# Masks and cap turned by the same six matmuls, GpSimd's waits joined to VectorE's tables, another ramp and another order in the router

### Which function is being tuned?

```python
# attention: q, k, v (2, 8, 768, 64), 16 centroids for each head
q_assign = argmax(q_n @ c_n.T); k_assign = argmax(k_n @ c_n.T)      # over clusters
scores = where(q_assign == k_assign, q @ k.T / sqrt(D), -1e9)
attn = exp(scores - max(scores)); attn /= sum(attn) + 1e-9
x = (attn @ v) reshaped to (1536, 512)
# experts: 8, 512 -> 1024 -> 512
logits = x @ w_gate; e = argmax(logits)
gate = softmax(logits)[e]
x = gate * (relu(x @ w1[e]) @ w2[e])
# last network: 512 -> 2048 -> 512
h = x @ w_in
out = (h * tanh(softplus(h))) @ w_out
```

### What does the change do?

The cap table moves into `natm`, which grows from 3C to 5C columns (C is 16), and from the second head on one set of six matmuls turns the caps of head h and the masks of head h+1 (`both_turn`). The factor of the masks moves from the turning matrix to ScalarE's copy. VectorE makes the one-hot tables before the last row maxima. GpSimd's split of q and k waits for the cap table instead of the cap's copy, and each first-expert chunk waits for a row of x (high part) and for the similarity tables (low part). The ramp has fewer filler transposes, the second head's similarities two maxima later, and ScalarE's table load later. In the router the last head's rows are added before the choice, ScalarE scales them before its exponential, one table is left out, VectorE makes one low chunk, the split of the first x block comes before the row tables, TensorE reads the first expert's end early and runs that expert in a loop of its own, and one early gather less is made.

```diff
             def split(m):
...
-                    pool.wait_ge(cap_in, m - 2)
+                    pool.wait_ge(nat_cap, m - 2)
...
             def first_weights(c):
+                head = c + 4
+                pool.wait_ge(x_ready, head)
                 pool.wait_ge(w0_loaded[c % STAGES], 16 * (c // STAGES + 1))
...
                 pool.wait_ge(w0_hi, c + 1)
+                pool.wait_ge(sim_chain, 4 * (head + 2) + 3)
                 nc.gpsimd.tensor_tensor(w_lo[0][:, c, :], stage[:, c % STAGES, :], w_hi[0][:, c, :].bitcast(F32),
                                         ALU.subtract).then_inc(w_ready, 1)
...
-            FETCHED = NTT + 2
+            FETCHED = NTT + 1
...
             fetch(4)
+            pool.wait_ge(w_ready, CHUNKS + 1)
+            pool.wait_ge(low_by_v, 1)
+            pool.sem_inc(w_ready, 1)
             for q in range(1, E + 1):
-                for c in range(1 if q == 1 else 0, CHUNKS):
+                for c in range(2 if q == 1 else 0, CHUNKS):
...
-            nc.scalar.preload_act_table_set("natural_log_exp_and_others")
             act.wait_ge(kq_loaded[0], 16)
             nc.scalar.copy(k1[0][:], zkq[0][:]).then_inc(zero_hi, 1)
...
             nc.scalar.copy(k1[1][:], zkq[1][:]).then_inc(hi_first, 1)
+            nc.scalar.preload_act_table_set("natural_log_exp_and_others")
...
-            act.wait_ge(lg_shift, B)
-            nc.scalar.activation(lg_exp[:], lg_exp[:], ACT.Exp).then_inc(lg_exped, 1)
             act.wait_ge(norm_chain, 4 * NH)
             act.wait_ge(out_taken, NH)
             for t in range(T):
                 ins = nc.scalar.mul(x[:, (B - 1) * T + t, DM - D:DM], fix[:, t, :], rden[:, t:t + 1])
             ins.then_inc(x_ready, 1)
+            act.wait_ge(lg_shift, B)
+            nc.scalar.activation(lg_exp[:], lg_exp[:], ACT.Exp).then_inc(lg_exped, 1)
...
             def cap_evict(h):
-                dve.wait_ge(cap_full, h + 1)
+                dve.wait_ge(mask_full, h + 2)
                 nc.vector.tensor_copy(q1[h % QB][D:D + C, :].rearrange("p (a c) -> p a c", a=2),
-                                      ps_w[0][0:C, :, 0:HALF]).then_inc(cap_in, 1)
+                                      ps_w[1][4 * C:5 * C, :, 0:HALF]).then_inc(cap_in, 1)
...
+                if turn_m:
+                    sim_hot(m)
                 if turn_n:
                     row_maxima(n, 5)
                     cap(n)
                 if group_of(i) is not None:
                     lg_take(group_of(i))
-                if turn_m:
-                    sim_hot(m)
...
             last_logits()
+            last_rows()
             choose(1, range(5))
...
-            last_rows()
             step(nc.vector.tensor_tensor(seen[:], seen[:], hot[:], ALU.subtract))
...
+            dve.wait_ge(w_hi_done, 2)
+            nc.vector.tensor_tensor(w_lo[1][:, 1, :], stage[:, 1, :], w_hi[1][:, 1, :].bitcast(F32),
+                                    ALU.subtract).then_inc(low_by_v, 1)
             nc.vector.memset(offs[:, 0:1], 0.0)
...
+            split_x(1, 1)
             step(nc.vector.tensor_reduce(gap_min[:], begun[:], AX.X, ALU.min))
...
-            split_x(1, 1)
             dve.wait_ge(gate_full, 1)
...
+            def both_turn(h):
+                pe.wait_ge(nat_cap, h + 1)
+                if h + 1 < NH:
+                    pe.wait_ge(nat_m, h + 2)
+                if group_of(h - 1) is not None:
+                    pe.wait_ge(lg_taken, group_of(h - 1) + 1)
+                turn(ps_w[1], natm[(h + 1) % 2], 5 * C, ident_r[:]).then_inc(mask_full, 1)
...
                 for j in range(T):
-                    if j == 3:
+                    if j == T - 1:
                         similarities(1)
                     if j >= 3:
-                        keep_busy(4, ps_w[1][:, 1, :])
+                        keep_busy(2, ps_w[1][:, 1, :])
                         pe.wait_ge(max_taken, j - 2)
                     maxima(0, j)
-                keep_busy(24, ps_w[1][:, 1, :])
+                keep_busy(14, ps_w[1][:, 1, :])
...
                 if now:
-                    cap_turn(i)
-                if turn_n:
-                    mask_turn(n)
+                    both_turn(i)
...
-            keep_busy(18, ps_s[:, 1, :])
+            pe.wait_ge(table_ready, 1)
+            first_end = pe.value_load(table[0:1, 1:2], min_val=1, max_val=BLOCKS - 2)
+            keep_busy(9, ps_s[:, 1, :])
             pe.wait_ge(gate_ready, 1)
...
-            keep_busy(6, ps_s[:, 1, :])
+            keep_busy(4, ps_s[:, 1, :])
...
-            over_blocks(pe, block_pe)
+            with pe.Fori(0, first_end) as g:
+                block_pe(g, 0, 0)
+            expert_blocks(pe, block_pe, 1, 1, 0)
+            with pe.Fori(1, E // 2) as ep:
+                for par in range(2):
+                    expert_blocks(pe, block_pe, ep * 2 + par, par, ep)
```

More of the change, by code:

```diff
@@ L87, in build @@
         lg_exp = sb("lg_exp", [P, NTT, E])
-        lg_eq = sb("lg_eq", [P, T, E])
         lg_id = sb("lg_id", [P, T, E])
@@ L136, in build @@
         ident_r = ab("ident_r", [P, P], F32R)
-        ident_b = ab("ident_b", [P, P], F32R)
         cen = ab("cen", [P, 2, D])
@@ L147, in build @@
         k1 = [ab(f"k1_{i}", [P, S], F32R) for i in range(QB)]
-        natm = [ab(f"natm{i}", [P, T, 3 * C], F32R) for i in range(2)]
-        nat_v = ab("nat_v", [P, T, C], F32R)
+        natm = [ab(f"natm{i}", [P, T, 5 * C], F32R) for i in range(2)]
         v1 = [ab(f"v1_{i}", [P, T, D + 2]) for i in range(3)]
@@ L324, in build @@
         lane_done = sem("lane_done")
+        low_by_v = sem("low_by_v")
         tok_full = sem("tok_full")
@@ L706, in _ @@
             nc.scalar.copy(k1[1][:], zkq[1][:]).then_inc(hi_first, 1)
+            nc.scalar.preload_act_table_set("natural_log_exp_and_others")
             def q_mask(n):
                 act.wait_ge(mask_full, n + 1)
-                nc.scalar.copy(q1[n % QB][D:D + C, :].rearrange("p (a c) -> p a c", a=2),
-                               ps_w[1][0:C, :, 0:HALF]).then_inc(qmask_in, 1)
+                nc.scalar.mul(q1[n % QB][D:D + C, :].rearrange("p (a c) -> p a c", a=2),
+                              ps_w[1][0:C, :, 0:HALF], -BIG).then_inc(qmask_in, 1)
             def save_o(h):
@@ L890, in _ @@
             for i in range(2):
-                nc.vector.tensor_scalar(natm[i][:], ident[:, 0:3 * C].unsqueeze(1).to_broadcast([P, T, 3 * C]),
+                nc.vector.tensor_scalar(natm[i][:], ident[:, 0:5 * C].unsqueeze(1).to_broadcast([P, T, 5 * C]),
                                         0.0, None, ALU.mult)
-            nc.vector.tensor_copy(ident_r[:], ident[:])
-            nc.vector.tensor_scalar(ident_b[:], ident[:], -BIG, None, ALU.mult).then_inc(cen_ready, 1)
+            nc.vector.tensor_copy(ident_r[:], ident[:]).then_inc(cen_ready, 1)
             dve.wait_ge(cen_loaded, 32)
@@ L949, in sim_hot @@
                                         ALU.not_equal)
-                nc.vector.tensor_tensor(natm[m % 2][:, :, 2 * C:], mid(iota[:], T), last(sim_mn[:, T:], C),
+                nc.vector.tensor_tensor(natm[m % 2][:, :, 2 * C:3 * C], mid(iota[:], T), last(sim_mn[:, T:], C),
                                         ALU.is_equal).then_inc(nat_m, 1)
             def cap_evict(h):
-                dve.wait_ge(cap_full, h + 1)
+                dve.wait_ge(mask_full, h + 2)
                 nc.vector.tensor_copy(q1[h % QB][D:D + C, :].rearrange("p (a c) -> p a c", a=2),
-                                      ps_w[0][0:C, :, 0:HALF]).then_inc(cap_in, 1)
+                                      ps_w[1][4 * C:5 * C, :, 0:HALF]).then_inc(cap_in, 1)
             def k_mask(n):
                 dve.wait_ge(mask_full, n + 1)
-                nc.vector.tensor_scalar(k1[n % QB][D:D + C, :].rearrange("p (a c) -> p a c", a=2),
-                                        ps_w[1][2 * C:3 * C, :, 0:HALF], -1.0 / BIG, None,
-                                        ALU.mult).then_inc(kmask_in, 1)
+                nc.vector.tensor_copy(k1[n % QB][D:D + C, :].rearrange("p (a c) -> p a c", a=2),
+                                      ps_w[1][2 * C:3 * C, :, 0:HALF]).then_inc(kmask_in, 1)
             def row_maxima(n, j):
@@ L973, in cap @@
                 dve.wait_ge(cap_chain, 2 * n + 2)
-                nc.vector.scalar_tensor_tensor(nat_v[:], natm[n % 2][:, :, 0:C].bitcast(F32), -BIG,
+                nc.vector.scalar_tensor_tensor(natm[(n + 1) % 2][:, :, 4 * C:], natm[n % 2][:, :, 0:C].bitcast(F32), -BIG,
                                                last(row_cap[:], C), ALU.mult, ALU.subtract).then_inc(nat_cap, 1)
@@ L1088, in choose @@
                     elif part == 1:
-                        nc.vector.tensor_tensor(lg_exp[:, bt, :], mine, last(lg_mx[:, bt], E), ALU.subtract
-                                                ).then_inc(lg_shift, 1)
-                        step(nc.vector.tensor_tensor(lg_eq[:], mine, last(lg_mx[:, bt], E), ALU.is_ge))
```

(20 more changed lines are left out.)

### What did one profiled run look like?

One profiled execution on the slowest core, in us unless ns is written; L12 is line 12 of the kernel. 1 busy time (PEld: TensorE's weight loads), 2 busy tenths in 40 slices (PEclk: granted clock), 3 DMA queues, 4 the chain that ended last, 5 costly groups with the idle time before them and its releaser, 6 DMA issues. The chain is left out here.

```text
span 823.2 us, 12236 instructions
## 1 busy us (share of the span) xinstructions
PE 795.1 (97%) x4186; PEld 648.8 (79%) x4187; DVE 589.1 (72%) x1059; ACT 339.3 (41%) x511; POOL 406.9 (49%) x300
## 2 busy tenths in 40 slices
PE   7999999999999999999999999989999999999996
PEld 7777776767767767787888888888998998998994
DVE  5676777787876758553544544569998888989884
ACT  3244433333333433124444323074654555554552
POOL 3453456555553001899999779165333322422422
PEclk9999999999999999999999999999999999999998
DMA  6523444333312031677888667370000000100100
GB/s 158 122 57 78 122 109 126 99 103 84 103 38 58 10 122 46 218 249 264 255 266 259 213 217 244 110 232 1 2 1 27 14 0 1 39 1 1 39 1 38
DMA packets 51567, 84.93 MB, mean 103 GB/s; under 512 B 17088, under 2 KB 23232, under 8 KB 51520
## 3 DMA queue, kind: packets, MB, share of 16 engines
q1 hardware_dynamic: 33184, 37.20, 15.8%
q10 hardware_dynamic: 15856, 39.00, 15.3%
q0 software_dynamic: 2480, 8.13, 2.8%
HBM read 60.51 MB, written 10.49 MB: 86 GB/s over the span
## 5 line engine op out<-in xcount | busy, mean ns | idle before, releaser
L626 POOL TENSOR_TENSOR w_lo<-stage,w_hi 128x1024 fp32r<-128x1024 f32 x72 | 171.7, 2416 | 60.5 <-ACT w_hi L817 31.9
L682 POOL TENSOR_TENSOR g_lo<-t_g,g_hi 128x384 fp32r<-128x384 f32 x64 | 69.7, 1090 | 178.4 <-ACT g_hi L856 178.4
L1359 PE MATMUL ps_o<-probs,v 128*65 128x384 f32 x384 | 139.8, 486 | 0.0
L817 ACT CAST w_hi<-stage 128x1024 fp32r<-128x1024 f32 x70 | 72.9, 1049 | 146.8 <-POOL w_lo L626 75.0
L748 ACT ACTIVATE probs<-ps_s 128x768 f32<-128x768 f32 x96 | 77.9, 811 | 128.4 <-PE ps_s L1348 128.4
L966 DVE TENSOR_REDUCE row_max<-ps_w 128x1 f32<-128x768 f32 x92 | 86.5, 953 | 34.2 <-PE ps_w L1413 33.9
L1708 PE MATMUL ps_in<-x_hi,w_hi 128*128 128x384 f32 x256 | 84.2, 337 | 1.7 <-ACT x_hi L845 1.7
L1708 PE MATMUL ps_in<-x_hi,w_lo 128*128 128x384 f32 x256 | 84.2, 336 | 0.0
L1708 PE MATMUL ps_in<-x_lo,w_hi 128*128 128x384 f32 x256 | 84.1, 336 | 0.0
L1359 PEld LDWEIGHTS ps_o<-probs,v 128*65 128x65 f32 x384 | 50.2, 137 | 38.7 <-issue 35.8
L1724 PE MATMUL ps_acc<-w_hi,g_hi 128*128 128x512 f32 x192 | 77.3, 402 | 2.2 <-ACT g_hi L856 1.1
(11 more groups left out here) (253 smaller groups left out, 1696.8 us busy)
## 6 DMA issues: line engine op xcount, KB each, us to landing
stage<-in_moe_w_dram ACTq DMA_DIRECT2D x56, 512.0 KB, 4.3
zkq<-in_kq_dram SPq DMA_DIRECT2D x16, 384.0 KB, 3.4
q<-k SPq DMA_DIRECT2D x30, 192.0 KB, 3.4
x_in<-xb SPq DMA_DIRECT2D x17, 256.0 KB, 4.3
y_rows<-y_sb SPq DMA_DIRECT2D x16, 256.5 KB, 4.3
stage<-in_moe_w_dram SPq DMA_DIRECT2D x8, 512.0 KB, 4.7
stage<-in_moe_w_in_dram ACTq DMA_DIRECT2D x8, 512.0 KB, 4.8
stage<-in_moe_w_out_dram ACTq DMA_DIRECT2D x8, 512.0 KB, 4.6
```

The lines of the kernel that those rows point to most:

```text
L626: nc.gpsimd.tensor_tensor(w_lo[par][:, c, :], stage[:, c % STAGES, :], w_hi[par][:, c, :].bitcast(F32), ALU.subtract).then_inc(w_ready, 1)
L682: nc.gpsimd.tensor_tensor(g_lo[s % GATES][:], t_g[:], g_hi[s % GATES][:].bitcast(F32), ALU.subtract).then_inc(g_ready, 1)
L817: nc.scalar.copy(w_hi[par][:, c, :], stage[:, c % STAGES, :]).then_inc(w_hi_done, 1)
L1359: ins = nc.tensor.matmul(ps_o[0:D + 1, a, 0:HALF], v1[h % 3][:, j, 0:D + 1], probs[j % 2][:, a * HALF:(a + 1) * HALF], start=(j == 0), sto ...
```

### How long did it take before?

| | before |
|---|---|
| time, median of 3 (lowest to highest) | 826.7 us (825.55 to 826.89) |
| profiled execution, its time / its span | 826.0 / 823.2 us |
| TensorE busy | 795.1 us, 97% of the span |
| VectorE busy | 589.1 us, 72% |
| ScalarE busy | 339.3 us, 41% |
| GpSimd busy | 406.9 us, 49% |
| mean granted TensorE clock | 0.995 |

### What was predicted before the run?

TensorE, 97% busy, was taken to bound the span; 2.0 + 5 + 2.3 + 0.8 + 0.4 + 1.3 = 11.8 us saved gave 815.0 us, 809.5 to 820.5 in 8 cases of 10.

### Faster or slower?

Faster: a run takes 1.3% less time than it did.

The kernel took 814.81 us in the median (813.86 to 815.63), against 826.7 us before: a ratio of 0.9868, 95% interval 0.9854 to 0.9883. The profiled execution has a span of 812.1 us (823.2 before). First the page of the changed kernel, then TensorE's waits over its whole span, the largest total first (waiting tile and line, releaser: us in all, times, longest).

The account below looks back on a forecast made before the run.

Parts of the forecast that it names:

- Heads: Eight heads with GpSimd's low weights: GpSimd waits for VectorE's equality table, removing TensorE's row-maxima waits (6.5 us); counted -5 us.
- router tables that might still meet the weights: In the heads: two router tables may still meet GpSimd's low weights, so -5 us was counted of 6.5 us.
- Turns: Six of twelve matmuls go, about 0.65 us per head, but scores await the cap's eviction: 0.15 us in 15 heads, -2.3 us.
- Ramp: At the start: similarities behind the fifth maxima close a 1.2 us VectorE hole, shorter filler lets TensorE follow: -2.0 us.
- Router and experts: Router: ScalarE's scaling goes 1.9 us earlier, then the token table binds the gather, -0.8 us; further -0.4 and -1.3 us.
- loop overhead: Router: TensorE's 1.1 us wait for the split x stays, less some loop overhead, -0.4 us.
- low weights that VectorE makes: Router: TensorE's 1.3 us wait for low weights goes with VectorE's chunk, -1.3 us.
- The way to a slower kernel: GpSimd's moved work hits VectorE's tables, cap's eviction waits 1 us per head; with shorter ramp fillers 830 us; slower 0.04.

### Why was the prediction right, and which of its terms were not?

The main cause of the gain is that GpSimd no longer makes the first expert's low weights at the moment VectorE makes the equality table of the similarities. In the kernel before that table took 2.08 us in the eight heads that have both, against 0.36 elsewhere; the row maxima behind it came late, and TensorE waited in just these eight heads. In the changed kernel it takes 0.35 us there and no such wait is left. Two waits of GpSimd ahead of each chunk of these weights (for a row of x and for the similarity tables), added alone to the kernel before, took it from 825.11 to 816.74 us, 8.4 of the 11.9 us that the whole change brought. With all of GpSimd's waits in the heads put back in the changed kernel, it took 824.67 us, and the eight waits were there again (8.3 us).

The prediction said this and had the path right: a wait of TensorE, behind a row maximum, behind a table, behind GpSimd. The Trainium skill's page "SBUF — State Buffer", section "Who interferes with whom", says that a VectorE instruction with two SBUF inputs contends with a GpSimd instruction that reads SBUF. The traces agree: the table has two SBUF inputs and ended 0.21 to 0.22 us behind GpSimd's low weights in each of the sixteen heads where it started within their first 0.6 us (eight in the kernel before, eight with GpSimd's waits put back), while a reduction of the same size beside these weights kept its 0.34 us.

One step was too simple. The prediction gave this to the new waits ahead of the weights. Taking them out of the changed kernel cost nothing (814.07 us): the split of q and k, which now waits for the cap table and not for the cap's copy, starts earlier, and the weights behind it then end as the table begins or 0.65 us ahead of it. The two edits do the same thing twice, and either would have been enough.

The sum was 11.8 us, and 11.9 us were measured (11.1 us between the two profiled spans, on which the terms below are read); that it came out so well is luck, for errors cancelled.

- Heads, -5 us for the waits that go: mis-sized. The eight heads lost 9.33 us; less 0.13 us each for the turn, as the other seven show, that is 8.3; with the waits of GpSimd alone all fifteen heads lost 8.24. The 6.5 us of waits were counted at the matmul, whose weight load stood idle longer (1.23 against 0.91 us in one such wait); the weight loads of that line had 9.5 us before them on the same account. And the 1.5 us set aside for router tables that might still meet the weights hardly came: one of the eight heads is 0.25 us longer than its like.
- Turns, -2.3 us: the path right, the work on it mis-sized. The prediction let six of twelve matmuls free 0.65 us of TensorE a head, nearly all of it lost to the scores' wait for the copied caps. The timelines show 0.30 us freed (1.02 us from the turn to TensorE's next work before, 0.72 after). The copy starts no earlier behind the turn (0.86 us before, 0.92 after) and the scores start 2.02 us behind it where it was 2.01, but their first two matmuls took 0.58 us instead of 0.81. With two sets of six matmuls put back the heads were 0.14 us longer, 2.1 us over fifteen.
- Ramp, -2.0 us for similarities moved back and fewer fillers: -1.72 in the two executions compared, and the start of one and the same ramp differs by 0.7 to 0.9 us between executions. The row maxima came 2.0 us earlier as expected; part was given back when the next table, 0.17 us before, was held for 1.32 us by GpSimd's split, and when the fillers ran at half clock.
- Router and experts, -0.8 us for an earlier gather, -0.4 for loop overhead, -1.3 for low weights that VectorE makes: the first came, the other two were lost again. The gather left 0.9 us earlier. The loop's entry shrank by more than forecast: from the end of the split's first part to the first expert matmul 0.83 us passed before and 0.06 after, and 0.73 with TensorE's side of the router put back. TensorE's wait for low weights is gone too. The step that failed is that the prediction held the way around them fixed. The turn of the gathered rows started 5.06 us after the gather's issue instead of 3.52, behind the gate's matmuls, with TensorE at clock 0.50 for 6.8 us; so the way from the gather to the first expert matmul grew from 5.74 to 6.98 us. Then TensorE waited 1.0 us for a VectorE that enters its first block late. From the last head's scores to the last network the kernel became 0.13 us longer and not 2.5 us shorter. From the gather to TensorE's first turn of `h_sb` 10.07 us passed before, 12.78 in the changed kernel and 12.50 with TensorE's side of the router put back, where the clock stayed at 1.00 up to that point and the kernel took 814.74 us: what remains of the change there, VectorE's order above all, holds the first block about where it is. That order alone was not put back.
- The last network took 0.67 us longer (283.49 against 282.82 us), which was not in the forecast. It goes with the change: the kernel before, and the same with the weights' two waits added, have 282.82 and 282.86 us, the six traces of kernels with the rest of the change 283.49 to 284.15. What in it does this stays open.

The way to a slower kernel, later weights and earlier splits that make the cap's copy a wait of 1 us in every head, did not happen: the scores start 0.14 us behind the copy.

### What carries over to other kernels?

When two engines collide, find where in the period each works and move one with a wait on the other's result; look first whether another edit of the same change has moved it already, since only taking out both shows what does the work. Instructions taken off the busiest engine shorten the kernel only by what the next wait does not give back: here 0.30 us of matmuls a head gave 0.14. Before fewer fillers or an earlier read are counted as a gain, look at the granted clock of that stretch and at the engine that is waited for next.

### What did the runs show of the hardware that was not expected?

- A tiny VectorE operation can pay for a whole GpSimd one. A row cap of 128x6 took 1.32 us instead of 0.17 and a conversion of 128x21 took 2.27 us instead of 0.18, each ending with the GpSimd operation that ran beside it. Both are `tensor_scalar` with one SBUF input. The Trainium skill's page "SBUF — State Buffer", section "Who interferes with whom", says that `tensor_scalar` can enter a mode that takes the shared port; the traces fit this, though they do not show the mode.
- It goes the other way too: a gather's issue on GpSimd took 2.02 us instead of 0.95 beside VectorE's low chunk of 1.22 us. The first gather, issued ahead of it, landed after 3.5 us all the same.
- Fillers did not keep the clock up: in the router, behind TensorE's early read of the first expert's end, eighteen took 3.59 us and the clock was 0.50 for 3.4 us, nine left it at 0.50 for 6.8 us. Without the early read eighteen took 2.18 us at 1.00, and the clock fell some 10 us later, behind a wait of 2.19 us. Nine without the early read were not run.
